# A tuned mixture-of-experts kernel on one core: transfers and split sums put in another order around the change of batch

**Trace summary.** How to read it: one execution, slowest core, us unless ns; L and a number is a source line. 1 busy time by engine, 2 the same in 40 slices (tenths; PEclk the granted TensorE clock), 3 DMA queues, 4 the chain that set the end, 5 groups by cost and what they waited for, 6 DMA issues and landing times.

```text
span 1360.6 us, 22616 instructions
## 1 busy us (share of the span) xinstructions
PE 1313.6 (97%) x8119; PEld 1243.4 (91%) x8119; DVE 875.1 (64%) x1510; ACT 580.6 (43%) x1155; POOL 495.4 (36%) x498
## 2 busy tenths in 40 slices
PE   8999999999999999999999999779999999999998
PEld 7899999999879898988989897679999999999998
DVE  8876687577786675656666574544645647464656
ACT  7874445263526263545445352232322424232232
POOL 6554030414253635444544523222241504233150
PEclk9999999999999999999999999889999999999999
DMA  9723121216486969687786966677878778777825
GB/s 331 236 85 109 38 79 56 78 47 240 178 328 229 379 226 358 254 315 298 290 331 252 356 247 263 231 268 229 278 223 284 244 237 282 224 268 231 275 105 171
DMA packets 138896, 311.31 MB, mean 229 GB/s; under 512 B 8000, under 2 KB 88224, under 8 KB 130592
## 3 DMA queue, kind: packets, MB, share of 16 engines
q1 hardware_dynamic: 138784, 309.82, 64.5%
HBM read 189.16 MB, written 120.64 MB: 228 GB/s over the span
## 4 chain that ended last, share of the span: by engine, by line
PE 78%; DMA 13%; DVE 6%; ACT 2%; POOL 1%; issue 1%; SPq 0%; ACTq 0%; DVEq 0%; POOLq 0%
PE bank L889 42%; PE bank L998 16%; PE bank L955 10%; DMA down_kept<-dsum_hl 8%; PE bank L958 5%; DMA fast_w<-down_kept 2%; PE bank L805 2%; DVE dsum_hl L1724 2%; PE bank L788 2%; DVE up_hl L1695 1%; PE bank L772 1%; DMA up_hl<-up_kept 1%; ACT dsum_hl L1323 1%; DMA even_share<-mix_kept 1%; POOL dsum L715 0%
## 5 line engine op out<-in xcount | busy, mean ns | idle before, releaser
L889 PE MATMUL bank<-xc_h,up_hl 128*128 128x384 f32 x2240 | 589.0, 337 | 29.8 <-DVE x_sb L1930 12.1
L889 PEld LDWEIGHTS bank<-xc_h,up_hl 128*128 128x128 f32 x2240 | 407.8, 188 | 39.5 <-DVE x_sb L1930 15.0
L889 PE MATMUL bank<-xc_l,up_hl 128*128 128x384 f32 x1120 | 375.8, 336 | 0.0
L958 PE MATMUL bank<-down_hl,hid_h 128*128 128x512 f32 x768 | 238.4, 392 | 2.8 <-DVE down_hl L1700 2.8
L998 PE MATMUL bank<-fast_h,fast_w 128*128 128x384 f32 x896 | 234.5, 337 | 1.7 <-DMA fast_w<-down_kept 1.6
L889 PEld LDWEIGHTS bank<-xc_l,up_hl 128*128 128x128 f32 x1120 | 211.3, 189 | 1.1
L958 PEld LDWEIGHTS bank<-down_hl,hid_h 128*128 128x128 f32 x768 | 143.3, 188 | 31.9 <-DVE down_hl L1700 4.5
L998 PEld LDWEIGHTS bank<-fast_h,fast_w 128*128 128x128 f32 x896 | 162.9, 187 | 3.2 <-DMA fast_w<-down_kept 3.2
L653 POOL TENSOR_TENSOR up_raw<-up_raw 128x256 f32<-128x256 f32 x48 | 48.5, 1011 | 297.6 <-DMA up_raw<-w_up 162.8
L998 PE MATMUL bank<-fast_l,fast_w 128*128 128x384 f32 x448 | 150.8, 337 | 0.0
L958 PE MATMUL bank<-down_hl,hid_l 128*128 128x512 f32 x384 | 149.9, 390 | 0.0
(11 more groups left out here) (159 smaller groups left out, 1814.6 us busy)
## 6 DMA issues: line engine op xcount, KB each, us to landing
up_kept<-up_hl SPq DMA_DIRECT2D x32, 1792.0 KB, 9.9
up_hl<-up_kept SPq DMA_DIRECT2D x32, 1792.0 KB, 7.6
fast_w<-down_kept SPq DMA_DIRECT2D x56, 1024.0 KB, 5.8
down_kept<-dsum_hl SPq DMA_DIRECT2D x32, 1024.0 KB, 8.8
up_raw<-w_up SPq DMA_DIRECT2D x48, 512.0 KB, 5.3
down_raw<-w_down SPq DMA_DIRECT2D x96, 256.0 KB, 3.2
down_kept<-down_hl SPq DMA_DIRECT2D x32, 512.0 KB, 6.0
v_sb<-vw SPq DMA_DIRECT2D x44, 256.0 KB, 4.4
```

Source lines behind the costliest of these rows:

```text
L889: mm = nc.tensor.matmul(ps[:, 0:HALF], a[quad % UP_BUFS][:, w, k, :], b[x][:, k, :], start=(n == 0 and not add), stop=(n == 5), skip_group ...
L958: mm = nc.tensor.matmul(ps[:], x[a][:, t // 3, t % 3 * P:t % 3 * P + P], w[b], start=start, stop=stop)
```

**Old kernel.**

| | before |
|---|---|
| time, median of 3 runs | 1364.25 us (1363.93 to 1364.4) |
| the profiled execution | 1362.35 us, span 1360.6 us |
| TensorE busy | 1313.6 us (97%), 8119 matmuls |
| VectorE, ScalarE, GpSimd busy | 875.1, 580.6, 495.4 us (64%, 43%, 36%) |
| DMA | 311.31 MB, mean 229 GB/s |
| mean granted clock | 0.993 |

**Task.**

```python
x = attention(q, k, v)                      # (1536, 512)
h = x @ moe_w_in                            # 512 -> 2048
x = (h / (1 + np.exp(-h))) @ moe_w_out      # 2048 -> 512
P = np.exp(x @ w_gate - max)                # 8 rounds of row and column normalisation
for e in range(8):
    h = np.maximum(x @ w1[e], 0.0)          # 512 -> 1024
    out += P[:, e:e + 1] * (h @ w2[e])      # 1024 -> 512
```

**Change tried.** At the change of batch (step 11): the shares of expert 0 (load_share(0)) are issued in step 7, not at the end of step 11; the sums of pair 1 are split and saved ahead of the new batch's x splits and of the first up load; down tiles 6 and 7 and the sums of pair 2 go ahead of the second up load, and the sums of pair 3 ahead of the third; only the third fast_w waits for the last sums' low part. In steps 5 to 11 VectorE's low part of pair 3 comes behind take(), the output additions. In step 4 the low parts are made by GpSimd. In steps 12 to 19 the fourth up load of a step is issued behind two of its fast_w loads.

```diff
--- before.py
+++ after.py
@@ -500,7 +500,8 @@
                             sp.wait_ge(up_ready, len(PIECES) * FAST_QUAD)
                             sp.wait_ge(down_ready, FT * FAST)
                             sp.wait_ge(down_summed, 4 * PAIRS_KEPT)
-                            sp.wait_ge(dsum_ready, PAIRS_KEPT)
+                            if m == 2:
+                                sp.wait_ge(dsum_ready, PAIRS_KEPT)
                         else:
                             sp.wait_ge(group_done, 2 * (m - 2))
                         for n in range(2):
@@ -544,14 +545,13 @@
                     if s > 0:
                         next_up(quad + 5)
                     if s == FAST - 1:
+                        save_sums(s, 1)
                         load_fast_up(FAST_QUAD)
-                        save_sums(s, 1)
                         next_down(tile + 6)
-                        load_fast_up(FAST_QUAD + 1)
                         next_down(tile + 7)
-                        load_fast_up(FAST_QUAD + 2)
                         save_pair(s, 2)
                         save_sums(s, 2)
+                        load_fast_up(FAST_QUAD + 1)
                     else:
                         for j in range(3):
                             if s + 1 in turns:
@@ -571,8 +571,10 @@
                     if s == GATE + 2:
                         sp.wait_ge(mix_copied, 1)
                         sp.dma_start(mix_kept[:], mix_rows()).then_inc(mix_saved, 16)
+                    if s == GATE + 3:
+                        load_share(0)
                     if s == FAST - 1:
-                        load_share(0)
+                        load_fast_up(FAST_QUAD + 2)
                         for m in range(3):
                             load_fast_w(m)
                     if blk == NBLK - 1:
@@ -583,10 +585,12 @@
                 for s in range(FAST, STEPS):
                     e, quad = s - FAST, s * FP
                     load_share(e + 1)
-                    for i in range(FP):
+                    for i in range(FP - 1):
                         load_fast_up(quad + UP_BUFS + i)
                     for k in range(7):
                         load_fast_w(7 * e + 3 + k)
+                        if k == 1:
+                            load_fast_up(quad + UP_BUFS + FP - 1)
                 for t in range(QB // 2, QB):
                     sp.wait_ge(rows_ready[0], t - QB // 2 + 1)
                     sp.dma_start(out[(QB + t) * P:(QB + t + 1) * P, :], rows_out[:, t, :]).then_inc(stored, 16)
@@ -737,17 +741,26 @@
                     if quad > FP and quad % FP == 1 and blocks[quad // FP - 1][1] < HALVES:
                         pool.wait_ge(hid_ready, 4 * (quad - 1))
                     sum_up(quad)
+                def low_sums(s, p):
+                    if s == GATE:
+                        pool.wait_ge(dsum_h_ready, p + 1)
+                        nc.gpsimd.tensor_tensor(dsum_l, dsum[:], dsum_h.bitcast(F32), ALU.subtract).then_inc(dsum_ready, 1)
+
                 for s in range(GATE, FAST):
                     quad = s * FP
                     sum_down(s, 0)
+                    low_sums(s, 0)
                     sum_down(s, 1)
+                    low_sums(s, 1)
                     if s < FAST - 1:
                         sum_up(quad + 5)
                     sum_down(s, 2)
+                    low_sums(s, 2)
                     if s < FAST - 1:
                         sum_up(quad + 6)
                         sum_up(quad + 7)
                     sum_down(s, 3)
+                    low_sums(s, 3)
                     if s < FAST - 2:
                         sum_up(quad + 8)
                 for n in range(QUADS - FAST_QUAD):
@@ -1439,13 +1452,15 @@
                     if blocks[s][1] < HALVES:
                         split_up((s + 1) * FP, 0)
                     turn = turns.index(s + 1) if s + 1 in turns else None
+                    if s == FAST - 1:
+                        high_sums(s, 1)
                     if turn is not None:
                         split_x(turn, 0)
                     split_up((s + 1) * FP, 1)
                     if turn is not None:
                         split_x(turn, 1)
                     split_up((s + 1) * FP, 2)
-                    if s >= GATE:
+                    if GATE <= s < FAST - 1:
                         high_sums(s, 1)
                     if s == GATE:
                         gate_down_work(s)
@@ -1845,7 +1860,7 @@
                         split_up(quad + 1, 2)
                     elif s == 0 and i == 1:
                         split_down(1)
-                    elif s >= GATE and i == 1:
+                    elif s > GATE and i == 1:
                         low_sums(s, 0)
 
                 def gate_down_work(s):
@@ -1859,14 +1874,12 @@
                     split_down(tile + 1)
                     round_on(5)
                     split_down(tile + 2)
-                    low_sums(s, 2)
                     split_up(quad + 1, 0)
                     round_on(6)
                     split_up(quad + 1, 1)
                     split_up(quad + 1, 2)
                     split_down(tile + 3)
                     round_on(7)
-                    low_sums(s, 3)
 
                 def down_work(s):
                     gate = s == GATE
@@ -1884,7 +1899,7 @@
                         split_up((s + 1) * FP, piece)
                     if turn is not None:
                         split_x(turn, 1)
-                    if s >= GATE:
+                    if GATE < s < FAST - 1:
                         low_sums(s, 1)
                     if gate:
                         gate_down_work(s)
@@ -2085,6 +2098,8 @@
                         quad_work(s, i)
                     down_work(s)
                     take(s)
+                    if s > GATE:
+                        low_sums(s, 3)
                 for s in range(FAST, STEPS):
                     for i in range(FP):
                         fast_quad(s, i)
```

**Effect.** New time over old: 1.0042, so close to no change.

The changed kernel takes 1370.56 us (median of 20 runs, 1366.37 to 1374.67) against 1364.32 us before (20 runs): the ratio is 1.0042, with a 95% interval of 1.0028 to 1.0056. It is slower by 0.4%. The profiled execution took 1372.64 us, with a span of 1370.8 us; before it was 1362.35 us and 1360.6 us, so the two traces differ by 10.2 us where the medians differ by 6.2 us. The traces show where, the medians how much.

The account below looks back on a forecast made before the run. TensorE was taken to bound the kernel at 97%. Gains of 5.5 us at the change of batch, 1 us for the clock and 2.5 us in ordinary steps sum to 9 us, giving 1355.2 us, range 1348.5 to 1361.0 us.

Parts of the forecast that it names:

- the fast steps: Steps 12 to 19: no term in the sum; only the strongest way to a slower kernel had them waiting more.
- strongest way to a slower kernel: Up loads behind saves and fast_w loads land late, every fast step waits about 1 us more: 1368 us; slower, chance 0.05.
- The shares in step 7: Shares, 11.45 us behind the last save at the change of batch, come off the path; no cost counted in step 7.
- The low sums in ordinary steps: In ordinary steps, two waits for the additions sum to 1.5 us; over seven step changes 2 to 3 us gained.
- GpSimd's work in the gate's step: In the gate's step, GpSimd's work was counted as nothing to 1 us.
- The change of batch: About 847 to 893 us: TensorE reaches its up load wait 10 us sooner, leaves it 4 to 7 us sooner.
- The extra microsecond for the clock: 1 us added to the gain for less time at the lower clock.

**Why the prediction was wrong.**

The prediction was 1355.2 us, 9 us faster, at 0.88; the kernel is 6.2 us slower, outside the range. Of the 15 us between the two, 7.9 us are a part of the change that the sum had no term for, and about 7 us a stall that it did not see.

**The main cause: the fast steps, priced at nothing.** The diff has a part that has nothing to do with the change of batch: in each step of batch 1 the fourth up load was moved behind two of the seven fast_w loads. That part alone makes the kernel before slower by 7.9 us (1370.23 against 1362.3 us, ratio 1.006, 1.0041 to 1.0079), and the change without it takes 1360.22 us (0.9983, 0.9966 to 1.0). The third fast_w has 8.4 us from the freeing of its buffer to its use (four groups of 2.1 us), and it takes 8.6 to 10.2 us with 1.8 MB of up weights issued 3.2 to 3.6 us ahead. TensorE waits 6.7 us in all for fast_w in the last 450 us with this part alone and 8.1 us in the changed kernel, against 1.6 us before. With half the bytes in that up load and the same order the time is that of the kernel before (0.9993) and the waits are gone. In the kernel before the up load is issued 4.2 us ahead of the first fast_w of a step and nearly all is in time. The prediction came near this only in its strongest way to a slower kernel, in which every fast step waits about 1 us more and which had a chance of 0.05. The size was right (1.2 us in each of seven), but it had the moved up loads late; late are the fast_w loads behind them, and TensorE waits for no up load there. The trace before gave signs of it: there fast_w lands in 5.4 to 5.8 us alone, and in 6.7 to 9.3 us when issued 4.2 us behind an up load.

The Trainium skill, in DMA: Bandwidth & Descriptors, Queues, rings and completion order, says that on each of the 16 DMA engines the descriptors of a queue row are taken in ring order. By that a load behind 1.8 MB waits for them, and these traces agree: 5.7 us to landing alone, 8.6 to 10.2 us behind the up load, at most 8.3 us behind half of it.

**The shares in step 7, priced at nothing.** The prediction took the shares as free once they were off the change of batch. They are 2 transfers of 192 KB, and now stand right ahead of two down tiles on which ScalarE's program order hangs. In step 8 TensorE waits 5.6 us, and works 4.3 us at 1.2 GHz behind the wait, an estimated 2.0 us more: the step takes 70.4 us instead of 63.5 us. With the shares in a 10 us gap of the queue in step 11 instead, the wait is 0.2 us and the kernel 6.4 us faster than with them in step 7 (1348.27 against 1354.7 us, both with the last low sums ahead of the additions). The new order of the low sums has a part in it: without it the shares in step 7 make a wait of only 1.7 us, and without the shares that order makes none in step 8. The traces show how the two meet. With the low sums behind the additions, the save of the sums and the shares behind it are issued 3.8 us ahead of the down tiles instead of 6.1 us, so the tiles land in 8.9 us instead of 7.2 us; and TensorE, which no longer waits for the additions, arrives 1.6 us sooner. This reading of the two traces is not tested by itself.

**The low sums in ordinary steps: less than forecast.** Forecast: 2 to 3 us gained, and nothing to 1 us for GpSimd's work in the gate's step. The waits for the additions did vanish, and the new order and place of all low sums, with nothing else changed, measures 0.9976 (0.9959 to 0.9992). But in the changed kernel the gate's step is 1.6 us longer, and steps 5 to 7 and 9 to 11 together are only 1.3 us shorter.

**The change of batch: right in mechanism, and nearly in size.** Forecast: the 9.1 us wait for the output additions goes, the last save is issued at about 852.5 us and landed near 862 us, the fourth up load is issued about 7 us sooner, TensorE's wait for it grows to some 14 us, and 4 to 7 us are kept. Measured against the same place of step 11: the wait for the additions is gone, the save is issued at 852.2 us (859.18 - 7.0), the queue goes on to the stores at 862.0 us, the up load is issued 5.5 us sooner (878.78 - 7.0 against 877.26 us), the wait is 18.2 us, and 5.2 us are kept. What was not seen is that putting the last low sums behind the additions costs here: the last save waits for them and the queue stands behind it. With only these put ahead again in that step, and the fast steps left alone, the kernel takes 1354.7 us instead of 1360.22 us and the wait is 11.4 us instead of 17.6 us. With the saves and loads reordered the additions' wait is gone without it: the parts at the change of batch alone are worth 7.5 us (0.993, 0.9904 to 0.9955).

**The extra microsecond for the clock: nearly right, by another way.** The time at 1.2 GHz did not shrink: 17.1 us in one stretch, before 6.8 + 10.2 us in two. But most of it now passes while TensorE waits. It works 3.4 us at 1.2 GHz instead of 3.0 + 4.3 us, and at the pace of 13 matmuls in place of 24 that is an estimated 1.8 us less. Part of it is in the 5.2 us already.

Mended in these places, and with the fourth up load of the new batch issued ahead of the output stores, the kernel takes 1343.61 us, 0.9843 (0.9818 to 0.9867) of before.

**What to carry to other kernels.**

A load that is issued as soon as its buffer is free has a fixed time until its use: count it in groups of work (here 4 times 2.1 us) and compare it with the landing time behind whatever is issued within that time ahead of it, before a large transfer is moved there. Judge every hunk of a diff by how often it runs: one that touches seven steps at 1.2 us outweighs the one place that the change is named for. When work is put behind other work to free a consumer, ask what else waits for it: at the change of batch the low sums released the last save, and the whole queue behind it.

**What the runs showed of the hardware that was not expected.**

Small transfers can be slow and make others slow: the shares of 192 KB have a median of 8.3 to 9.6 us to landing in the fast steps, where 1 MB of fast_w takes 5.7 us. In step 8 with the shares ahead of them, the two down tiles of 256 KB took 9.0 us, though the DMA engines were busy for only half of that stretch (598 to 616 us, changed kernel):

```profile
q1 hardware_dynamic: 2159, 3.20, 50.4%
...
down_raw<-w_down SPq DMA_DIRECT2D x2, 256.0 KB, 9.0
...
even_share<-mix_kept SPq DMA_DIRECT2D x2, 192.0 KB, 10.0
```

The same two tiles with the shares in step 11 instead, the same stretch:

```profile
down_raw<-w_down SPq DMA_DIRECT2D x2, 256.0 KB, 3.6
```

A load's place had a price at either end: behind two fast_w loads 1.2 us a step, behind all seven about 2.3 us a step (13.9 us in six waits), ahead of all next to nothing.

Idle time can also cost clock, but not all of the time at the lower clock is lost: of the 6.8 us at 1.2 GHz around the stall in step 8, 2.5 us passed while TensorE was idle anyway, and the other 4.3 us cost an estimated 2.0 us. The Trainium skill, in TensorE: Matmul & The Clock Gate, What's actually happening, has just these two levels, and the trace agrees (0.5 and 1.0 of 2.4 GHz, nothing between).
